# Attention and two MLPs on one core: gate and value products of two token chunks formed from seven block products

## Chip, cores and metric

The kernel runs on one core of a Trainium2 chip. The metric is device time in microseconds (us). TensorE (PE) multiplies, VectorE (DVE) and ScalarE (ACT) read its results from PSUM, GpSimd (POOL) works in SBUF alone, SyncE (SP) issues the loads and stores.

## What is computed

Windowed attention with four sink columns over 2 x 8 heads x 768 positions, then an MLP, then a gated MLP, over 1536 tokens of width 512.

```python
def _moe_ref(x, w_in, w_out):            # d_ff = 2048
    h = x @ w_in
    g = h * (1.0 / (1.0 + np.exp(-1.702 * h)))
    return (g @ w_out).astype(np.float32)

def _moe2_ref(x, w_gate, w_val, w_out):  # d_ff = 1536
    gate = 1.0 / (1.0 + np.exp(-(x @ w_gate)))
    val = x @ w_val
    return (gate * val @ w_out).astype(np.float32)

def reference(**kwargs):
    ...
    attn_out = _attn_ref(**attn_kwargs)
    x = np.ascontiguousarray(attn_out.transpose(0, 2, 1, 3)).reshape(B * S, H * D)
    x = _moe_ref(x=x, **moe_kwargs)
    return _moe2_ref(x=x, **moe2_kwargs)
```

## The kernel before

The tokens are cut into three chunks of 512 columns (chunk 0, 1, 2). For each chunk four phases follow: **up** (16 products of `w_in` tiles with x), **down1** (16 products that add the hidden tiles up to y, four PSUM banks), **gate and value** (12 pairs of products of y) and **down2** (12 products into four output banks). A product has four parts, one for each 128 rows of the inner width, and each part is three matmuls of 512 columns (`product`: high x high, high x low, low x high), since each f32 operand is split in a high and a low part. So a chunk has 68 products, 272 parts (the code counts them with q, one slot a part) and 816 matmuls.

Every engine runs the same count of q, and at each q a helper says what it does there; within an engine the order is fixed, and semaphores tie the engines together. ACT makes the high part of the weights (`weights_high`, L459, 1024 columns at a time), squashes with tanh (`squash`, L519) and copies high parts (`g_high` L473, `y_high` L523). POOL makes the low part of the weights (`weights_low`, L411). DVE multiplies gate and value (`gate`, L680) and makes low parts (`g_low` L685, `y_low` L689). SP loads weights, nine steps of two products ahead.

Attention is cut in 96 units (a head of a tile of 128 tokens). The first 32 are done ahead of chunk 0. The units of chunk 1 run beside the products of chunk 0, and those of chunk 2 beside chunk 1: `slot_base` puts unit n at q = 7n, with a gap where y is split. In a unit PE makes scores (L785), DVE masks (L607), ACT takes exponents (L465), DVE normalises (L631 to L646), PE transposes two units later (L795, L796) into one bank, ACT and DVE split the transposed probabilities (`pt_hi` L485, `pt_lo` L618), and PE weighs the values (L823). A transpose waits for the `pt_lo` of the unit before it. When the second batch begins (unit 48), DVE makes its sink columns (`k_sinks`, L591 and L593), and the scores of unit 48 wait for them.

## Time and profile before

| | |
|---|---|
| time, median of 3 runs | 702.9 us (702.66 to 704.64) |
| the profiled execution | 701.92 us, of which the span is 700.1 us |
| granted TensorE clock, mean | 0.998 |
| PE busy | 680.4 us, 97% of the span |
| DVE, ACT, POOL busy | 345.2, 355.8, 397.1 us |

The page gives each engine's busy time, then the span in 40 slices, then the chain of work that ended last. Matmuls overlap, so that the time of one is read from the start of one to the start of the next, not from its duration.

### The profile page before, as it was taken

How to read it: one execution, taken by the hardware profiler on the slowest of the kernel's cores; microseconds unless marked ns; L12 is line 12 of the kernel's file. 1: busy time of each engine (PE TensorE's matmuls, PEld its weight loads, DVE VectorE, ACT ScalarE, POOL GpSimd, SP SyncE). 2: the span in 40 equal slices, each digit the busy share in tenths (PEclk: the TensorE clock that was granted, in tenths of full speed). 3: DMA queues.
4: the chain of work that ended last, by engine and by line, in shares of the span. 5: the costliest groups of instructions: out<-in, count | busy, mean ns of one | idle time of the engine just before them, and what ended most of it. 6: DMA issues, size and time to landing. Idle time of an engine off the chain costs nothing.

```text
span 700.1 us, 10744 instructions
## 1 busy us (share of the span) xinstructions
PE 680.4 (97%) x3634; PEld 562.8 (80%) x3634; DVE 345.2 (49%) x881; ACT 355.8 (51%) x728; POOL 397.1 (57%) x495
## 2 busy tenths in 40 slices
PE   7878999999999999999999999999999999999998
PEld 6767888887788888888888788888888888788886
DVE  7687456665645464365757555545322322211231
ACT  4888456565555555456565455545433443332331
POOL 6566455677366465565766664644555667554540
PEclk9999999999999999999999999999999999999999
DMA  6624333332323432433133233222242223222001
GB/s 175 197 84 129 147 128 99 121 108 89 120 95 103 136 98 85 150 121 133 66 133 121 91 107 121 78 74 91 89 152 91 91 100 111 90 91 93 28 1 60
DMA packets 26390, 73.41 MB, mean 105 GB/s; under 512 B 3904, under 2 KB 3904, under 8 KB 26336
## 3 DMA queue, kind: packets, MB, share of 16 engines
q1 hardware_dynamic: 26016, 72.20, 30.8%
q10 hardware_dynamic: 320, 0.52, 0.3%
q8 instruction: 29, 0.48, 0.3%
q14 instruction: 25, 0.20, 0.1%
HBM read 69.57 MB, written 3.15 MB: 104 GB/s over the span
## 4 chain that ended last, share of the span: by engine, by line
PE 88%; DVE 1%; issue 1%; ACT 0%; ACTq 0%
PE ps L838 22%; PE ps L840 22%; PE ps L839 22%; PE ps L920 5%; PE ps L922 5%; PE ps L921 5%; PE ps L823 1%; PE ps L824 1%; PE ps L785 1%; PE ps L825 1%; PE ps L786 1%; PE ps L795 1%; PE ps L796 1%; PE ps L832 1%; DVE x_lo L689 0%
## 5 line engine op out<-in xcount | busy, mean ns | idle before, releaser
L411 POOL TENSOR_TENSOR w_lo<-w_raw,w_hi 128x256 fp32r<-128x256 f32 x408 | 313.5, 800 | 225.5 <-ACT w_hi L459 224.6
L838 PE MATMUL ps<-x_hi,w_hi 128*128 128x512 f32 (+2 forms) x488 | 195.0, 400 | 1.1 <-DVE x_lo L689 1.1
L839 PE MATMUL ps<-x_lo,w_hi 128*128 128x512 f32 (+2 forms) x488 | 189.4, 388 | 0.0
L840 PE MATMUL ps<-x_hi,w_lo 128*128 128x512 f32 (+2 forms) x488 | 189.4, 388 | 0.0
L459 ACT ACTIVATE w_hi<-w_raw 128x1024 fp32r<-128x1024 f32 x102 | 107.9, 1058 | 110.3 <-PE ps L840 90.2
L680 DVE SCALAR_TENSOR_TENSOR g_raw<-g_raw,ps 128x512 f32<-128x512 f32 x84 | 57.8, 688 | 140.9 <-PE ps L840 78.5
L685 DVE TENSOR_TENSOR g_lo<-g_raw,g_hi 128x512 fp32r<-128x512 f32 x84 | 73.5, 875 | 86.3 <-ACT g_hi L473 86.0
L840 PEld LDWEIGHTS ps<-x_hi,w_lo 128*128 128x128 f32 x488 | 91.6, 188 | 19.2
L838 PEld LDWEIGHTS ps<-x_hi,w_hi 128*128 128x128 f32 x488 | 91.7, 188 | 16.3 <-DVE x_lo L689 2.4
L519 ACT ACTIVATE g_raw<-ps 128x512 f32<-128x512 f32 x84 | 50.1, 597 | 105.3 <-PE ps L840 105.1
L839 PEld LDWEIGHTS ps<-x_lo,w_hi 128*128 128x128 f32 x488 | 92.0, 189 | 14.0
L838 PE MATMUL ps<-g_hi,w_hi 128*128 128x512 f32 x192 | 77.4, 403 | 0.0
L840 PE MATMUL ps<-g_hi,w_lo 128*128 128x512 f32 x192 | 75.1, 391 | 0.0
L839 PE MATMUL ps<-g_lo,w_hi 128*128 128x512 f32 x192 | 75.1, 391 | 0.0
L473 ACT ACTIVATE g_hi<-g_raw 128x512 fp32r<-128x512 f32 x84 | 52.3, 623 | 37.8 <-PE ps L922 24.7
L465 ACT ACTIVATE probs<-scores,neg_max 128x260 f32<-128x260 f32 x96 | 48.5, 506 | 29.6 <-DVE neg_max L607 29.4
L920 PE MATMUL ps<-w_hi,g_hi 128*128 128x512 f32 x144 | 57.0, 396 | 0.0
L921 PE MATMUL ps<-w_lo,g_hi 128*128 128x512 f32 x144 | 56.1, 390 | 0.0
L922 PE MATMUL ps<-w_hi,g_lo 128*128 128x512 f32 x144 | 56.1, 390 | 0.0
L607 DVE CUSTOM_DVE_ANT_0 scores<-ps,masks 128x260 f32<-128x260 f32 x96 | 40.5, 423 | 25.0 <-PE ps L786 24.8
L392 POOL TENSOR_TENSOR k_lo<-k_raw,k_hi 128x512 fp32r<-128x512 f32 x23 | 30.3, 1317 | 29.6 <-ACT k_hi L445 29.6
L840 PEld LDWEIGHTS ps<-g_hi,w_lo 128*128 128x128 f32 x192 | 36.0, 188 | 7.8
(81 smaller groups left out, 971.6 us busy)
## 6 DMA issues: line engine op xcount, KB each, us to landing
w_raw<-in_w SPq DMA_DIRECT2D x102, 512.0 KB, 3.3
q_raw<-in_q_t SPq DMA_DIRECT2D x48, 128.0 KB, 3.6
...
k_sink_raw<-in_k_sink SPq DMA_DIRECT2D x4, 8.0 KB, 3.1
```

The lines of the kernel that those rows point to most:

```text
L411: pool.tensor_tensor(w_lo[:, slot, at:at + part], w_raw[:, slot, at:at + part], w_hi[:, slot, at:at + part].bitcast(F32), ALU.subtract).th ...
L459: act.activation(w_hi[:, slot, :], w_raw[:, slot, :], ACT.Copy).then_inc(w_hi_ready, 1)
L473: act.activation(g_hi[:, g % G_RING, :], g_raw[:, slot_of(g), :], ACT.Copy).then_inc(g_hi_done, 1)
L519: act.activation(g_raw[:, slot_of(g), :], ps[:, bank, :], ACT.Tanh, scale=0.851 if f < F1 else 0.5).then_inc(squash_done, 1)
L680: dve.scalar_tensor_tensor(g_raw[:, slot, :], g_raw[:, slot, :], 1.0, ps[:, bank, :], ALU.add, ALU.mult).then_inc(gate_done, 1)
L685: dve.tensor_tensor(g_lo[:, at, :], g_raw[:, slot_of(g), :], g_hi[:, at, :].bitcast(F32), ALU.subtract).then_inc(g_ready, 1)
L838: pe.matmul(ps[:, bank, to], hi, act_hi, start=first, stop=False, skip_group_check=True)
L839: pe.matmul(ps[:, bank, to], hi, act_lo, start=False, stop=False, skip_group_check=True)
L840: return pe.matmul(ps[:, bank, to], lo, act_hi, start=False, stop=last, skip_group_check=True)
L920: pe.matmul(bank, hi, w_hi[:, slot, at], start=f == 0, stop=False)
L921: pe.matmul(bank, hi, w_lo[:, slot, at], start=False, stop=False)
L922: last = pe.matmul(bank, lo, w_hi[:, slot, at], start=False, stop=f == F2 - 1)
```

## The change

Chunks 1 and 2 lose their own gate-and-value phases. After chunk 0 is complete, chunk 1 does up and down1, then chunk 2 does up and down1, then one joint phase makes gate and value of both chunks, then both down2 phases follow.

In the joint phase a **step** s (12 of them; gates are even, values odd) covers two tiles of 128 outputs and both chunks. Seen as 2 x 2 blocks (two output tiles by two halves of the width, two halves by two chunks), it has seven block products p = 1 to 7 (Strassen's scheme in Winograd's form) in place of eight. A block product is two parts, six matmuls. Products 1 and 2 take y of chunk 1; the others take five **terms** T1, T2, T3, T4 and B22, made of y of both chunks, each two tiles of 512 columns with high and low part. The weights of a step have seven blocks of 256 columns: three from memory and four sums (`wide_sums`, DVE). Products 1, 6, 5, 3 add up in one bank, which ACT copies out after 1, 6 and 5 (`joint_copy`); DVE adds the copies to the banks of 2 and 7 (`joint_sum`: C11, C22, C21). Banks come in pairs by s, so a product of s waits for those of s-2 to be read.

Attention of chunks 1 and 2 is one row of 64 units, with 46/8 = 5.75 slots a unit in place of 7. `k_sinks` of the second batch is moved from the normalising of unit 47 to its masking. Loads of 512 KB: 66 + 12 + 12 in place of 102.

The diff, cut to its core:

```diff
-HOLE, AFTER_HOLE = 18, 4 * GATED + 6
...
+HOLE, HOLE_WIDTH = 21, 10
 OFF_SCORE, OFF_TRANSPOSE, OFF_WEIGH = 0, 1, 2
 OFF_NORMALISE, OFF_MASK, OFF_PT_LOW = 0, 1, 3
 OFF_PT_HIGH, OFF_EXPONENT, OFF_X, OFF_SPLIT = 2, 2, 3, 3
...
-    return 7 * n if n < HOLE else AFTER_HOLE + 7 * (n - HOLE)
...
-    if c == NCH - 1:
-        return []
...
-    return [(off, n) for n in range(CHUNK_UNITS + W_LAG) for off in range(4) if slot_base(n) + off == q]
...
+    return 46 * n // 8 + (HOLE_WIDTH if n >= HOLE else 0)
...
+T2, T1, T3, B22, T4 = range(5)
...
+TERM = {6: T2, 7: T3, 5: T1, 3: B22, 4: T4}
...
+def joint_order():
+    order = [(0, 1), (0, 2), (1, 1), (0, 6), (1, 2), (0, 5), (0, 7)]
+    for s in range(1, JOINT):
+        order += [(s, 1), (s, 2)] if s > 1 else []
+        order += [(s - 1, 3), (s, 6), (s - 1, 4), (s, 7), (s, 5)]
+    return order + [(JOINT - 1, 3), (JOINT - 1, 4)]
+ORDER = joint_order()
+C11, C22, C12, C21 = range(4)
...
+def sums_beside(s, p):
+    if p == 2:
+        return ([(s - 1, C22)] if s > 1 else []) + [(s, C11)]
+    if p == 3:
+        return [(s, C22)] if s in (0, JOINT - 1) else []
+    return [(s, C21)] if p == 4 else []
...
+        def wait_consumed(eng, s, made):
+            eng.wait_ge(joint_gated if s % 2 else joint_squashed, 4 * (s // 2) + made + 1)
...
+            def wide_low(s):
...
+                    raw = w_raw[:, slot, at + 2 * P:at + 4 * P] if at < 6 * P else w_raw[:, SUM_SLOTS[s % 2], at - 6 * P:at - 4 * P]
+                    pool.tensor_tensor(w_lo_wide[:, wide, at:at + 2 * P], raw, w_hi_wide[:, wide, at:at + 2 * P].bitcast(F32),
+                                       ALU.subtract).then_inc(wide_ready, 1)
...
+            def fourth_term():
+                pool.wait_ge(y_raw_ready, KT)
+                for k in range(2):
+                    pool.wait_ge(t_made, 2 * T2_MADE + k + 1)
+                    pool.tensor_tensor(t_raw[:, T4, k, :], y_raw[:, 2 + k, :], t_raw[:, T2, k, :], ALU.subtract).then_inc(t4_made, 1)
+                for k in range(2):
+                    pool.wait_ge(t_hi_ready, 2 * T4 + k + 1)
+                    pool.tensor_tensor(t_lo[:, T4, k, :], t_raw[:, T4, k, :], t_hi[:, T4, k, :].bitcast(F32), ALU.subtract).then_inc(t4_ready, 1)
             qk_low_parts(1)
...
+                        if u % GROUP == 2:
+                            v_low_parts(u // GROUP + 1)
+            for s in range(JOINT):
+                wide_low(s)
...
+            def wide_high(s):
+                slot, wide = RAW_SLOTS[s % 3], WIDE_SLOTS[s % 3]
...
+                else:
+                    act.wait_ge(joint_done, PLACE[s - 3, 4])
+                act.activation(w_hi_wide[:, wide, 0:6 * P], w_raw[:, slot, 2 * P:8 * P], ACT.Copy).then_inc(wide_hi_ready, 1)
+                act.wait_ge(wide_summed, 4 * s + 4)
+                act.activation(w_hi_wide[:, wide, 6 * P:WIDE], w_raw[:, SUM_SLOTS[s % 2], :], ACT.Copy).then_inc(wide_hi_ready, 1)
...
+            def t_high(term, k):
+                if term == B22:
+                    act.wait_ge(y_summed, KT * NCH)
...
+                    source = t_raw[:, term, k, :]
+                act.activation(t_hi[:, term, k, :], source, ACT.Copy).then_inc(t_hi_ready, 1)
...
+            def joint_copy(s, p):
+                act.wait_ge(joint_done, PLACE[s, p])
...
+                    wait_consumed(act, s - 2, C22)
+                to = {1: copied1, 6: copied6, 5: copied5}[p]
+                act.activation(to[:, s % 2, :], ps[:, Y_JOINT[s % 2], :], ACT.Copy).then_inc(joint_copied, 1)
...
+            def joint_squash(s, made):
+                if made == C12:
+                    act.wait_ge(joint_done, PLACE[s, 3])
+                else:
+                    act.wait_ge(joint_summed, SUMMED[s, made])
...
...
+            for k in range(2):
+                t_high(T2, k)
+            for s, p in ORDER:
+                if p in (1, 6, 5):
+                    joint_copy(s, p)
+                for beside in {(0, 1): [T1], (0, 6): [T3, B22], (0, 5): [T4]}.get((s, p), []):
+                    for k in range(2):
+                        t_high(beside, k)
+                if p == (6 if s else 5) and s % 2 == 0:
+                    joint_squash(s, C11)
+                if p == 3 and s % 2 == 0:
+                    joint_squash(s, C22)
+                    joint_squash(s, C12)
+                if p == 7:
+                    if s % 2 == 1:
+                        joint_squash(s - 1, C21)
+                if p == 5 and s + 2 < JOINT:
...
+            def wide_sums(s):
...
+                s1, s2, s3, s4 = (made[:, 2 * P * n:2 * P * n + 2 * P] for n in range(4))
+                wait_load(dve, STEPS + s)
+                if s < 2:
+                    dve.wait_ge(w_ready, W_PARTS * (STEPS - 1 + s))
+                else:
+                    dve.wait_ge(wide_ready, 7 * (s - 1))
+                dve.tensor_tensor(s1, a21, a22, ALU.add).then_inc(wide_summed, 1)
+                dve.tensor_tensor(s3, a11, a21, ALU.subtract).then_inc(wide_summed, 1)
+                dve.wait_ge(wide_summed, 4 * s + 1)
+                dve.tensor_tensor(s2, s1, a11, ALU.subtract).then_inc(wide_summed, 1)
+                dve.wait_ge(wide_summed, 4 * s + 3)
+                dve.tensor_tensor(s4, a12, s2, ALU.subtract).then_inc(wide_summed, 1)
...
+            def t_make(term, k):
+                if term == T1:
+                    dve.wait_ge(y_summed, KT * 2 + k + 1)
+                    dve.wait_ge(y_raw_ready, KT)
+                    a, b = ps[:, Y_BANKS[k], :], y_raw[:, k, :]
+                elif term == T2:
+                    dve.wait_ge(y_summed, KT * 2 + 2 + k + 1)
+                    dve.wait_ge(t_made, 2 * T1_MADE + k + 1)
+                    a, b = ps[:, Y_BANKS[2 + k], :], t_raw[:, T1, k, :]
+                else:
+                    dve.wait_ge(t_made, 2 * T2_MADE + k + 1)
+                    a, b = t_raw[:, T2, k, :], y_raw[:, k, :]
+                dve.tensor_tensor(t_raw[:, term, k, :], a, b, ALU.subtract).then_inc(t_made, 1)
...
+            def t_low(term, k):
+                dve.wait_ge(t_hi_ready, 2 * term + k + 1)
+                source = ps[:, Y_BANKS[2 + k], :] if term == B22 else t_raw[:, term, k, :]
+                dve.tensor_tensor(t_lo[:, term, k, :], source, t_hi[:, term, k, :].bitcast(F32), ALU.subtract).then_inc(t_ready, 1)
...
+            def joint_sum(s, made):
+                if made == C11:
+                    dve.wait_ge(joint_copied, COPIED[s, 1])
+                    dve.wait_ge(joint_done, PLACE[s, 2])
+                    bank = ps[:, V_JOINT[s % 2], :]
+                    dve.tensor_tensor(bank, bank, copied1[:, s % 2, :], ALU.add).then_inc(joint_summed, 1)
+                elif made == C22:
+                    dve.wait_ge(joint_copied, COPIED[s, 5])
...
+                    dve.wait_ge(joint_done, PLACE[s, 7])
+                    to = copied5[:, s % 2, :]
+                    dve.tensor_tensor(to, ps[:, Z_JOINT[s % 2], :], to, ALU.add).then_inc(joint_summed, 1)
...
+                    dve.wait_ge(joint_copied, COPIED[s, 6])
...
                         normalise(u - N_LAG)
-                        if u - N_LAG + 1 == TPS * H:
-                            k_sinks(1)
-                    if off == OFF_MASK and n < CHUNK_UNITS:
+                    if off == OFF_MASK and n < LATE_UNITS:
                         dve.wait_ge(scored, u + 1)
                         dve.wait_ge(exponents, u - 1)
                         mask_and_max(u)
-                    if off == OFF_PT_LOW and 0 <= n - T_LAG < CHUNK_UNITS:
+                        if u + 1 == TPS * H:
+                            k_sinks(1)
+                    if off == OFF_PT_LOW and 0 <= n - T_LAG < LATE_UNITS:
                         pt_low(u - T_LAG)
                     if off == OFF_X and n >= W_LAG and (u - W_LAG) % GROUP == GROUP - 1:
                         x_low((u - W_LAG) // GROUP)
                         if u - W_LAG + 1 == TPS * H:
...
+            for term in (T1, T2):
+                for k in range(2):
+                    t_make(term, k)
+            for k in range(2):
+                t_low(T2, k)
+            for k in range(2):
+                t_low(T1, k)
+            for k in range(2):
+                t_make(T3, k)
+            for term in (T3, B22):
+                for k in range(2):
+                    t_low(term, k)
+            for s, p in ORDER:
+                for made_in, made in sums_beside(s, p):
+                    joint_sum(made_in, made)
+                    if made_in % 2 == 1:
+                        joint_gate(made_in, made)
+                if p == 3 and s % 2 == 1:
+                    joint_gate(s, C12)
+                    if s == JOINT - 1:
+                        g_low(ALONE_G + 2)
+                if p == 6 and s < JOINT - 2:
+                    wide_sums(s + 2)
+                if (s, p) == (JOINT - 1, 6):
+                    g_low(ALONE_G)
...
+            def joint_product(s, p):
...
+                pe.wait_ge(wide_ready, 7 * s + WEIGHT_PLACE[p])
+                if s == 0 and p in TERM:
+                    pe.wait_ge(t4_ready if p == 4 else t_ready, 2 if p == 4 else 2 * TERM[p] + 2)
+                if s >= 2 and p in (1, 2, 7):
+                    wait_consumed(pe, s - 2, {1: C12, 2: C11, 7: C21}[p])
+                if s == 1 and p in (2, 7):
+                    pe.wait_ge(t_made, 2 * T1_MADE + (1 if p == 2 else 2))
+                if p in (6, 5, 3):
+                    pe.wait_ge(joint_copied, COPIED[s, {6: 1, 5: 6, 3: 5}[p]])
+                if p == 4:
+                    pe.wait_ge(joint_summed, SUMMED[s, C22])
+                for k in range(2):
+                    act_hi, act_lo = joint_operand(p, k)
+                    last = product(bank, lambda w: (w_hi_wide if w is w_hi else w_lo_wide)[:, wide, at + k * P:at + k * P + P], act_hi, act_lo,
+                                   p in (1, 2, 7) and k == 0, p in (3, 2, 4) and k == 1)
+                last.then_inc(joint_done, 1)
...
+                joint_product(s, p)
+            joint_down2(0)
+            joint_product(JOINT - 1, 3)
+            joint_down2(1)
+            joint_product(JOINT - 1, 4)
+            for j in range(2, 2 * F2):
+                joint_down2(j)
```

DVE around `k_sinks` of the second batch (k_hi, k_lo), before. L607 with scores is the masking of a unit, L631 to L646 the normalising of the unit ahead of it.

```order
L618 TENSOR_TENSOR pt_lo<-ps,pt_hi 128x256
L685 TENSOR_TENSOR g_lo<-g_raw,g_hi 128x512
L631 TENSOR_SCALAR guarded<-total 128x1
L637 RECIPROCAL inverse<-guarded 128x1
L644 TENSOR_SCALAR probs_sink<-probs,inverse 128x4
L646 TENSOR_SCALAR probs_n<-probs,inverse 128x256
L591 CAST k_hi<-k_sink_raw 128x8x4
L593 TENSOR_TENSOR k_lo<-k_sink_raw,k_hi 128x8x4
L607 ISA scores,neg_max<-ps,masks 128x260
```

The same place on DVE in the changed kernel (L890 is the masking, L914 the first row of a normalising):

```order
L929 TENSOR_SCALAR probs_n<-probs,inverse 128x256
L890 ISA scores,neg_max<-ps,masks 128x260
L890 ISA neg_max 128x1
L874 CAST k_hi<-k_sink_raw 128x8x4
L876 TENSOR_TENSOR k_lo<-k_sink_raw,k_hi 128x8x4
L901 TENSOR_TENSOR pt_lo<-ps,pt_hi 128x256
L1032 TENSOR_TENSOR g_lo<-g_raw,g_hi 128x512
L914 TENSOR_SCALAR guarded<-total 128x1
```

The two k rows moved from behind the normalising of unit 47, next to the masking of unit 48, to a place ahead of it, behind the masking of unit 47.

DVE where chunk 2 goes from down1 to gate and value, before, with what each row waits for (L685 is a low part of down1, L689 the low part of y, L680 a gate):

```order
L680 SCALAR_TENSOR_TENSOR g_raw<-g_raw,ps 128x512 [waits hidden_done,squash_done]
L685 TENSOR_TENSOR g_lo<-g_raw,g_hi 128x512 [waits g_hi_done] x14
L689 SCALAR_TENSOR_TENSOR x_lo<-ps,x_hi 128x512 [waits y_hi_ready] x4
L680 SCALAR_TENSOR_TENSOR g_raw<-g_raw,ps 128x512 [waits hidden_done,squash_done] x11
L685 TENSOR_TENSOR g_lo<-g_raw,g_hi 128x512 [waits g_hi_done] x2
```

DVE where chunk 2 goes from down1 to the joint phase, changed kernel (L995 makes terms, L1000 their low parts, L1007 is C11, L1012 C22, L1026 a gate, L976 the first row of `wide_sums`; spare_hi holds y of chunk 1 there):

```order
L995 TENSOR_TENSOR t_raw<-ps,spare_hi 128x512 [waits y_raw_ready,y_summed] x2
L995 TENSOR_TENSOR t_raw<-ps,t_raw 128x512 [waits t_made,y_summed] x2
L1000 TENSOR_TENSOR t_lo<-t_raw,t_hi 128x512 [waits t_hi_ready] x4
L995 TENSOR_TENSOR t_raw<-t_raw,spare_hi 128x512 [waits t_made] x2
L1000 TENSOR_TENSOR t_lo<-t_raw,t_hi 128x512 [waits t_hi_ready] x2
L1000 TENSOR_TENSOR t_lo<-ps,t_hi 128x512 [waits t_hi_ready] x2
L1007 TENSOR_TENSOR ps<-ps,t_raw 128x512 [waits joint_done,joint_copied]
L976 TENSOR_TENSOR w_raw<-w_raw 128x256 [waits wide_ready,w_loaded3]
...
L1007 TENSOR_TENSOR ps<-ps,t_raw 128x512 [waits joint_done,joint_copied]
L1026 SCALAR_TENSOR_TENSOR g_raw<-g_raw,ps 128x512 [waits joint_squashed,joint_summed]
L1012 TENSOR_TENSOR spare_lo<-ps,spare_lo 128x512 [waits joint_done,joint_copied]
```

Four rows became fourteen for the terms, and behind them stand C11 of step 0, the four sums of step 2, C11 and a gate of step 1, and only then C22 of step 0.

PE at the same place, before: the first parts of a gate product, each waiting for the low part of y.

```order
L840 MATMUL ps<-g_hi,w_lo 128x512
L838 MATMUL ps<-x_hi,w_hi 128x512 [waits y_ready,w_ready]
L839 MATMUL ps<-x_lo,w_hi 128x512
L840 MATMUL ps<-x_hi,w_lo 128x512
L838 MATMUL ps<-x_hi,w_hi 128x512 [waits y_ready]
```

PE in the changed kernel, the first row alone of products (0,5), (0,7), (0,3), (1,6) and (0,4), written as (s,p):

```order
L1228 MATMUL ps<-t_hi,w_hi 128x512 [waits joint_copied,t_ready,wide_ready]
...
L1228 MATMUL ps<-t_hi,w_hi 128x512 [waits t_ready,wide_ready]
...
L1228 MATMUL ps<-t_hi,w_hi 128x512 [waits joint_copied,t_ready,wide_ready]
...
L1228 MATMUL ps<-t_hi,w_hi 128x512 [waits joint_copied,wide_ready]
...
L1228 MATMUL ps<-t_hi,w_hi 128x512 [waits joint_summed,t4_ready,wide_ready]
```

The wait for y became waits for terms, for ACT's copies and, at (0,4), for C22 from DVE.

## Rows read from the trace of the kernel before

**Rows 1.** The page: span, busy time, granted clock by slices, chain by engine.
```profile
span 700.1 us, 10744 instructions
PE 680.4 (97%) x3634; PEld 562.8 (80%) x3634; DVE 345.2 (49%) x881; ACT 355.8 (51%) x728; POOL 397.1 (57%) x495
...
PEclk9999999999999999999999999999999999999999
...
PE 88%; DVE 1%; issue 1%; ACT 0%; ACTq 0%
```
**Rows 2.** Stretches of chunk 2 and the tail: stretch, length, busy of each engine.
```profile
598.00:664.00 66.00, 65.62 (x290) 54.00 (x289) 11.11 (x16) 21.58 (x28) 34.37 (x48) 1.00 0.23 79
...
696.80:700.10 3.30, 0.00 (x0) 0.00 (x0) 0.69 (x1) 0.00 (x0) 0.00 (x0) 0.99 0.69 255
```
**Rows 3.** Waits of PE from 78 us on: in total, times, longest.
```profile
PE ps L838 <- DVE x_lo L689: 1.1, 3, 0.4
PE ps L785 <- issue: 1.0, 1, 1.0
```
**Rows 4.** Timeline (start, length), chunk 2 from down1 to gate and value.
```profile
597.58 0.39 PE L839 MATMUL ps<-g_lo,w_hi 128*128 128x512 f32 x1
597.80 0.39 PE L840 MATMUL ps<-g_hi,w_lo 128*128 128x512 f32 x1
598.03 0.39 PE L838 MATMUL ps<-x_hi,w_hi 128*128 128x512 f32 x1
...
599.25 0.58 ACT L523 ACTIVATE x_hi<-ps 128x512 fp32r<-128x512 f32 x1
...
599.84 0.39 PE L840 MATMUL ps<-x_hi,w_lo 128*128 128x512 f32 x1
599.87 0.69 DVE L689 SCALAR_TENSOR_TENSOR x_lo<-ps,x_hi 128x512 fp32r<-128x512 f32 x1 [0.99 <-ACT x_hi L523]
600.61 0.50 PE L838 MATMUL ps<-x_hi,w_hi 128*128 128x512 f32 x1 [0.38 <-DVE x_lo L689]
600.95 0.39 PE L839 MATMUL ps<-x_lo,w_hi 128*128 128x512 f32 x1
```
**Rows 5.** Timeline around the second batch's sink columns.
```profile
162.84 0.39 PE L840 MATMUL ps<-g_hi,w_lo 128*128 128x512 f32 x1
...
163.98 0.19 DVE L593 TENSOR_TENSOR k_lo<-k_sink_raw,k_hi 128x32 fp32r<-128x32 f32 x1
164.27 0.36 PE L785 MATMUL ps<-k_hi,q_hl 128*128 128x260 f32 x1 [1.04 <-issue]
```
**Rows 6.** Groups by shape, 511 to 664 us: count, busy us, mean ns, idle before.
```profile
L680 DVE SCALAR_TENSOR_TENSOR g_raw<-g_raw,ps 128x512 f32<-128x512 f32 x27 | 18.6, 688 | 82.2 <-PE ps L840 51.4 <-ACT g_raw L519 30.8
...
L459 ACT ACTIVATE w_hi<-w_raw 128x1024 fp32r<-128x1024 f32 x28 | 29.6, 1058 | 38.9 <-PE ps L840 38.6
L519 ACT ACTIVATE g_raw<-ps 128x512 f32<-128x512 f32 x28 | 16.7, 598 | 44.6 <-PE ps L840 44.6
...
L411 POOL TENSOR_TENSOR w_lo<-w_raw,w_hi 128x256 fp32r<-128x256 f32 x112 | 87.0, 808 | 66.5 <-ACT w_hi L459 66.5
```
**Rows 7.** Queries by tile: duration in ns, min/median/max.
```profile
L685 DVE TENSOR_TENSOR g_lo<-g_raw,g_hi x84: 677/816/1714, 119.1 to 689.4; 128x512 fp32r<-128x512 f32 x84
...
L646 DVE TENSOR_SCALAR probs_n<-probs,inverse x64: 340/883/912, 81.2 to 482.8; 128x256 f32<-128x256 f32 x64
```
**Rows 8.** POOL at 128x512, 79 to 511 us, as Rows 6.
```profile
L392 POOL TENSOR_TENSOR k_lo<-k_raw,k_hi 128x512 fp32r<-128x512 f32 x14 | 18.7, 1335 | 11.5 <-ACT k_hi L445 11.5
```
**Rows 9.** Timeline: a transpose, its split, the next transpose.
```profile
258.33 0.27 PE L795 MATMUL ps<-ident,probs_n 128*128 128x128 f32 x1
...
258.75 0.38 ACT L485 ACTIVATE pt_hi<-ps 128x256 fp32r<-128x256 f32 x1 [0.19 <-PE ps L796]
...
261.82 0.41 DVE L618 TENSOR_TENSOR pt_lo<-ps,pt_hi 128x256 fp32r<-128x256 f32 x1
...
263.76 0.27 PE L795 MATMUL ps<-ident,probs_n 128*128 128x128 f32 x1
```

More of the change, by code:

```diff
@@ L55, in slot_base, with parts_at, where @@
 def slot_base(n):
-    return 7 * n if n < HOLE else AFTER_HOLE + 7 * (n - HOLE)
-def parts_at(c, q):
-    if c == NCH - 1:
-        return []
-    return [(off, n) for n in range(CHUNK_UNITS + W_LAG) for off in range(4) if slot_base(n) + off == q]
+    return 46 * n // 8 + (HOLE_WIDTH if n >= HOLE else 0)
+def parts_at(q):
+    return [(off, n) for n in range(LATE_UNITS + W_LAG) for off in range(4) if slot_base(n) + off == q]
+def where(i):
+    c = sum(i >= first for first in FIRST_TILE) - 1
+    return c, i - FIRST_TILE[c]
@@ new lines, in split_beside, with y_beside @@
+    return None
+def y_beside(i, k):
+    c, r = where(i - 1 if k == 0 else i)
+    return (c, (k - 1) % KT) if r == GATED - 1 and c < 2 and i < ALONE else None
+JOINT = F2
+WIDE = 7 * 2 * P
+RAW_SLOTS, SUM_SLOTS, WIDE_SLOTS, OUT_SLOTS = (1, 2, 3), (4, 0), (1, 2, 0), (2, 3, 4, 0, 1)
+OUT_STEPS = F2
+LOAD_SLOTS = [i % RING for i in range(STEPS)] + [RAW_SLOTS[i % 3] for i in range(JOINT)] + [OUT_SLOTS[i % RING] for i in range(OUT_STEPS)]
+WEIGHT_AT = {1: 256, 2: 512, 3: 1536, 4: 0, 5: 768, 6: 1024, 7: 1280}
@@ L139, in build @@
         g_lo = sb("g_lo", [P, G_RING, CH], F32R)
+        attention_at_byte = nc.sbuf_base + -nc.sbuf_base % 32
         q_raw = sb("q_raw", [P, H, P])
@@ L586, in _ @@
+            for j in range(2 * F2):
+                c, f = divmod(j, F2)
+                if j + 2 < 2 * F2:
+                    g_high(ALONE_G + j + 2)
+                for b in ([j + 1] if j in (2, 3) else [j // 2 + 3] if j % 2 == 0 and 4 <= j < 2 * (OUT_STEPS - 3) else []):
+                    out_weights_high(b)
+                if f == F2 - 1:
+                    copy_even(c + 1, 0)
+                    copy_even(c + 1, 2)
         @block.vector
@@ L769, in _ @@
+            for j in range(2 * F2):
+                c, f = divmod(j, F2)
+                if 3 <= j + 2 < 2 * F2:
+                    g_low(ALONE_G + j + 2)
+                if f == F2 - 1:
+                    copy_odd(c + 1, 1)
+                    copy_odd(c + 1, 3)
         @block.tensor
```

552 lines of the change are left out of this document (375 added, 177 removed).

## Prediction, made before the changed kernel ran

> **What bounds the kernel now.** I read the page first. PE is busy for 680.4 of 700.1 us at full granted clock, and the chain that ended last is 88% PE [rows 1]. PE's list of waits after 78 us holds two entries, together 2.1 us [rows 3], while DVE, ACT and POOL are idle for a third to a half of the span. So from there on time is a count of matmuls times the time from one start to the next, and another engine matters only where it makes PE wait.
>
> The timeline gives the price: 597.58, 597.80, 598.03, so 0.227 us a matmul of 512 columns [rows 4]. The stage of gate and value confirms it over a long stretch: 66.0 us for 288 matmuls with 0.65 us of waiting in it [rows 2, 4], (66.0 - 0.65)/288 = 0.227.
>
> **What the change removes.**
>
> *Products.* Gate and value of two chunks are 2 x 24 products x 12 = 576 matmuls. After: 12 steps x 7 x 6 = 504. The order of instructions shows the same 72 less, and no other matmul added. 72 x 0.227 = **16.3 us off**, all of it on the path, since PE has next to no idle time to lose it in. The Trainium skill (TensorE: Matmul & The Clock Gate, Back-to-back issue gap) gives about 131 ns as the sustained spacing at 512 columns; by that the saving would be an estimated 9.4 us. The trace has 227 ns in every stage here, so the sum stays with the row.
>
> *Two waits for y.* After the first part of gate, PE starts at 600.61 where 600.07 was due, and the next start is 0.11 late: 0.65 us, because the fourth low part of y ends at 600.56, behind a weight copy on ACT [rows 4]. There are three of these [rows 3]. Chunk 0 keeps its own; in chunk 1 y is now split under the up products of chunk 2 (its banks are wanted 2.7 us apart, ACT's two copies of 0.60 take 1.2 each); in chunk 2 it gives way to the terms, priced below. **1.3 us off.**
>
> *The sink columns.* At 162.84 a matmul starts, the next, the scores of unit 48, at 164.27: 1.43 less 0.23 is 1.2 us of waiting. The page calls it "issue", but DVE's `k_lo` ends at 164.17, just ahead [rows 5], and these scores wait for it. Moved behind the masking of unit 47, it has nearly five slots, over 3 us, before they come. **1.2 us off.**
>
> **What it adds.** Durations: a DVE operation of 512 columns with one side in PSUM 0.69; an ACT copy or tanh of 512 columns 0.60, of 1024 1.06 and so about 0.80 for 768; POOL 0.81 for 256 columns [rows 6], 1.33 for 512 [rows 8]. A DVE operation with two SBUF inputs is not so plain: `g_lo` takes 0.68 to 1.71 with the middle at 0.82, and at 256 columns the nearest row is 0.34 to 0.91 [rows 7]; I take 0.82 beside POOL and 0.69 where POOL rests, and for a sum of 256 columns 0.43, half of 0.82 and a little, as the nearer row by kind.
>
> *Start of the joint phase.* Let 0 be the time at which its first product can start; a product is 6 x 0.227 = 1.36 us, and its result is out some 0.25 later (0.39 - 0.23 of the last matmul and a tenth). DVE makes T1 and T2 from -1.8 to 1.05, as the banks of y come. ACT splits T2 to 1.7, copies (0,1) to 2.35, splits T1 to 3.65. DVE's low parts: T2 to 2.7, T1 to 4.6, then makes T3 to 6.0. PE meanwhile does (0,1), (0,2), (1,1) to 4.1, then (0,6), (1,2), (0,5), which find T2 and T1 ready. ACT, after the copy of (0,6) at 6.3, splits T3 to 7.6; DVE ends its low part at 8.4. (0,7) was due at 8.2, so it is 0.3 late. B22 follows at 9.8, in time for (0,3). Then DVE's order bites: C11 of step 0 to 10.5, four sums to 12.2, C11 and gate of step 1 to 13.6, and only then C22 of step 0, to 14.3. (0,4) waits for that, and was due at 12.6: 1.75 late. (1,5) then finds its copy at 16.2, due 17.1. Together **2.0 us on**. POOL's T4, queued ahead of the low weights of step 2, ends at 12.7, the first of those weights at 13.5 and (2,1) comes after 18: covered. Low end: all SBUF operations at 0.68 and sums at 0.34 give 1.1. High end: eight at 1.25 instead of 0.82 and the sums of step 2 at 0.91 add 3.4 + 1.9 = 5.3, so 7.5 with the rest.
>
> *Each later step.* PE has 42 x 0.227 = 9.5 us a step. DVE: 4 x 0.43 + 3 x 0.69 + 2 x 0.69 = 5.2. ACT: three copies and two tanh 3.0, weights 1.9, together 4.9 on average. POOL 7 x 0.81 = 5.7, less than the 8 x 0.81 for two products of both chunks before. The tightest place: ACT copies (s-1,5) to 0.85, the two weight parts to 2.8, then (s,1) to 3.5, and (s,6) needs it at 4.1: 0.6 of slack. The others have 1.9 and more. So **0**.
>
> *End of the joint phase.* Products (11,3) and (11,4) are set between the first down2 products of 2.7 us, which hide their copies and sums; the third product's low parts are queued 3 us ahead. The banks of chunks 1 and 2 are apart. **0**. The tail (3.3 us, [rows 2]) has the same four copies and stores. Stores of chunk 1 now stand behind all loads on SP, and chunk 2's copies wait for them: 12 products, 33 us, lie between.
>
> *Attention.* The work is the same, so PE's share is too. What shrinks is the slack. The tightest unit I found: transposed at 258.33, split late on DVE at 261.82 to 262.23, next transpose at 263.76, 1.53 us of slack [rows 9]. The seven slots took 5.43 us, 0.78 each. Closer by 1.25 slots it loses 1.0; where the step is 5 slots, 1.55, all of it. Busier queues can eat a little more: from 0 to 0.6 us at each of ten tight units, 0 to 6 us. Since nothing waits at seven slots [rows 3], I take **0.5 us on**.
>
> **The sum.** Against the profiled execution, 701.92: - 16.3 - 1.3 - 1.2 + 2.0 + 0.5 = 685.6. That execution lies 1.0 under the median of the runs, 702.9, so I predict 686.5.
>
> **Rivals.**
>
> *A dearer start.* DVE's SBUF operations meet POOL at every turn. `g_lo` varies by 2.5 times while operations with a PSUM side stay at 0.69 [rows 6, 7], as if it waited at times for most of a POOL instruction. Were that so for each of the eight term operations, the high end above, 7.5 for 2.0, gives **692**. Against it: POOL is idle from 4 to 10 us by my count. The Trainium skill (SBUF — State Buffer, SBUF: two separate sides) says that DVE and GpSimd share one pair of ports by an exclusive lock held for a whole instruction, also against a DVE operation with two SBUF inputs; the spread of `g_lo` agrees with it.
>
> *Attention squeezed.* Ten or so units lose 0.6 each: 6 for 0.5, also **692**. For it: 1.53 us is the slack with chunk 0's own down2, and more units now lie there. Against it: most have 3 us and more left.
>
> *Every step late, slower than before.* ACT starts the second weight part of s+1 at 1.65 us into step s only if DVE's four sums are done; behind it stands the copy of (s,1). With 0.6 of slack, PE begins to wait once those sums end later than 2.2 us into the step, and the whole saving, 18.8 us, is gone when twelve steps are 1.6 late each, sums ending at 3.8. At 1.7 us late each the time is 686.5 + 12 x 1.7 = **707**. Against it: by the chain above the sums end near 7 us into the step before, 5 us ahead of that point, and even at 0.91 and 0.69 DVE has 7.6 of 9.5 us.
>
> *A little less late*, 1.3 us a step: 686.5 + 15.6 = **702**, no change. That the saving is not made at all is ruled out by the order: 72 matmuls are gone.
>
> **How the numbers follow.** Forecast 686.5 with 0.72; dearer start 0.11; attention squeezed 0.09; every step late 0.05; a little less late 0.03. About 0.3% (2.1 us) is what a measurement of this kernel can tell from no change, so faster 0.92, same 0.03, slower 0.05. The range: with the start at 1.1 and attention at 0 the sum is 685.1, and 2 us below that for what I priced too high, 683. Above, both 692 cases lie inside, and a part of each together: 694. Left out is the case of late steps and a joint worst case, some 0.12.
>
> **What would show it.** After: PE's waits should name products of the joint phase near its start alone, about 2 us, (0,4) the largest, with a C22 sum of DVE behind it; no wait at the scores of unit 48; one wait for y in place of three; 0.227 us a matmul in the joint phase, about 115 us for its 504. Wrong would be: waits of ACT's copies at each step, a spacing over 0.23 in the joint phase, or `pt_lo` waits all along chunk 0.

## The result and the profile after

The changed kernel takes 694.1 us (692.3 to 694.9, four runs) beside 702.8 for the kernel before, timed with it: ratio 0.987, interval 0.985 to 0.988. It is 8.7 us faster, where 16.3 were forecast; the time lies at the upper end of the range, 694. The profiled execution is one of 694.76, its span 693.0.

The page after (first line: span; then busy time of each engine; granted clock in 40 slices; the chain that ended last), for [rows 1]:

```profile
span 693.0 us, 10838 instructions
PE 667.6 (96%) x3562; PEld 550.7 (79%) x3562; DVE 406.5 (59%) x975; ACT 375.0 (54%) x774; POOL 399.6 (58%) x487
...
PEclk9999999999999999999999999999998999999999
...
PE 81%; DVE 5%; issue 2%; ACT 1%; DVEq 0%; ACTq 0%
```

PE has 3562 matmuls for 3634, the 72 that the sum took off. But its busy time fell by 12.8 us, not 16.3: some matmuls took longer. One slice of the clock, which begins at 519.75 (30 x 693.0/40), shows an 8 where before had only 9. And DVE's share of the chain rose from 1% to 5%.

PE's waits from 78 us on (in total, times, longest), for [rows 3]:

```profile
PE ps L1228 <- DVE spare_lo L1012: 3.7, 1, 3.7
PE ps L1228 <- DVE g_raw L963: 0.8, 1, 0.8
PE ps L1309 <- DVE g_raw L963: 0.6, 1, 0.6
PE ps L1185 <- DVE pt_lo L901: 0.6, 1, 0.6
PE ps L1228 <- DVE g_lo L1032: 0.3, 1, 0.3
```

The entries for y and for the second batch's sink columns are gone; the forecast had kept one for y. What came: 3.7 us where C22 (L1012) is waited for, two waits for a gate (L963), one for a transpose's split (L901), one for a low part (L1032).

Three stretches of the joint phase (stretch, length, busy time and count of PE, PEld, DVE, ACT, POOL, clock, DMA):

```profile
502.50:519.20 16.70, 12.91 (x56) 10.09 (x55) 16.52 (x21) 10.33 (x18) 10.17 (x10) 0.97 0.09 31
519.20:526.00 6.80, 6.80 (x18) 5.37 (x19) 3.48 (x5) 2.09 (x4) 3.40 (x4) 0.57 0.25 81
526.00:620.00 94.00, 94.00 (x417) 77.81 (x416) 58.99 (x83) 43.99 (x70) 53.81 (x67) 1.00 0.18 64
```

The third line is what the change was forecast to be: 94 us without a gap, 94.0/415 = 0.227 us a matmul (415 start in it; the count takes in those that only touch it). The first has the wait, with DVE busy for 16.5 of 16.7 us. The second, right behind the wait, has 18 matmuls in 6.8 us at a mean granted clock of 0.57: part of it lies at the lower of the clock's two levels (1.2 and 2.4 GHz).

All engines at (0,4), start and length, idle time ahead in brackets:

```profile
512.37 2.74 POOL L588 TENSOR_TENSOR t_lo<-t_raw,t_hi 128x512 fp32r<-128x512 f32 x2 [5.08 <-ACT t_hi L747]
512.76 1.20 DVE L976 TENSOR_TENSOR w_raw<-w_raw 128x256 f32<-128x256 f32 x1
513.88 1.51 DVE L977 TENSOR_TENSOR w_raw<-w_raw 128x256 f32<-128x256 f32 x1
515.07 1.77 POOL L578 TENSOR_TENSOR w_lo<-w_raw,w_hi 128x256 fp32r<-128x256 f32 x2
515.16 0.39 PE L1230 MATMUL ps<-t_hi,w_lo 128*128 128x512 f32 x1
515.31 0.95 DVE L979 TENSOR_TENSOR w_raw<-w_raw 128x256 f32<-128x256 f32 x1
516.30 0.83 DVE L981 TENSOR_TENSOR w_raw<-w_raw 128x256 f32<-128x256 f32 x1
517.05 0.69 DVE L1007 TENSOR_TENSOR ps<-ps,t_raw 128x512 f32<-128x512 f32 x1
517.77 0.69 DVE L1026 SCALAR_TENSOR_TENSOR g_raw<-g_raw,ps 128x512 f32<-128x512 f32 x1
518.37 0.68 DVE L1012 TENSOR_TENSOR spare_lo<-ps,spare_lo 128x512 f32<-128x512 f32 x1
519.20 0.76 PE L1228 MATMUL ps<-t_hi,w_hi 128*128 128x512 f32 x1 [3.65 <-DVE spare_lo L1012]
519.77 0.63 PE L1229 MATMUL ps<-t_lo,w_hi 128*128 128x512 f32 x1
520.19 0.63 PE L1230 MATMUL ps<-t_hi,w_lo 128*128 128x512 f32 x1
...
525.19 0.39 PE L1230 MATMUL ps<-t_hi,w_lo 128*128 128x512 f32 x1
525.42 0.39 PE L1228 MATMUL ps<-t_hi,w_hi 128*128 128x512 f32 x1
```

DVE's order is the forecast one: sums (L976 to L981), C11 and gate of step 1, then C22 of step 0. The sums are not of the forecast size: from 512.76 to 517.13, 4.4 us for 1.7. They lie beside POOL's low parts of T4 (L588) and of the weights (L578). After the wait the starts are 0.42 us apart (519.77 to 520.19); at 525.19 they are 0.23 apart again. Below I count a wait from starts: from the last matmul ahead of it, 515.16, to the second one behind it, 519.77, are 4.61 us, less 2 x 0.227, so 4.15. The profile's 3.65 is the idle time alone.

*A common mark.* The profiled executions differ ahead of 78 us, in a part that the change leaves alone:

```profile
79.70 0.34 PE L1175 MATMUL ps<-k_hi,q_hl 128*128 128x260 f32 x1
```

These are the scores of unit 32 in the kernel after. Before they start at 78.02, and in the kernels below between 77.65 and 80.45. I count from them to the span's end, which is free of that: before 700.1 - 78.02 = 622.1, after 693.0 - 79.70 = 613.3. All terms of the prediction lie behind the mark, so it forecast 622.1 - 16.3 = 605.8. That leaves 7.5 us to explain.

### The profile page after: what moved, and what is told of

Read it like the earlier page. It is cut to its first block, busy times and chain, and to the rows that moved or that the text cites. A ratio compares the mean times of both kernels' runs of the same rounds, so it can differ in the third digit from the quotient of the medians.

```text
span 693.0 us, 10838 instructions
## 1 busy us (share of the span) xinstructions
PE 667.6 (96%) x3562; PEld 550.7 (79%) x3562; DVE 406.5 (59%) x975; ACT 375.0 (54%) x774; POOL 399.6 (58%) x487
## 4 chain that ended last, share of the span: by engine, by line
PE 81%; DVE 5%; issue 2%; ACT 1%; DVEq 0%; ACTq 0%
PE ps L1228 20%; PE ps L1229 20%; PE ps L1230 20%; PE ps L1309 5%; PE ps L1310 5%; PE ps L1311 5%; PE ps L1213 1%; PE ps L1214 1%; PE ps L1215 1%; DVE t_lo L1000 1%; PE ps L1176 1%; PE ps L1175 1%; PE ps L1185 1%; PE ps L1186 1%; DVE g_lo L1032 1%
## 5 line engine op out<-in xcount | busy, mean ns | idle before, releaser
L1228 PE MATMUL ps<-x_hi,w_hi 128*128 128x512 f32 (+2 forms) x344 | 138.1, 401 | 0.0
L1230 PE MATMUL ps<-x_hi,w_lo 128*128 128x512 f32 (+2 forms) x344 | 133.4, 388 | 0.0
L1229 PE MATMUL ps<-x_lo,w_hi 128*128 128x512 f32 (+2 forms) x344 | 133.3, 388 | 0.0
L1032 DVE TENSOR_TENSOR g_lo<-g_raw,g_hi 128x512 fp32r<-128x512 f32 x76 | 66.7, 880 | 74.3 <-ACT g_hi L682 74.2
L578 POOL TENSOR_TENSOR w_lo<-w_raw,w_hi 128x256 fp32r<-128x256 f32 x84 | 68.0, 844 | 50.0 <-ACT w_hi L650 48.5
L640 ACT ACTIVATE w_hi<-w_raw 128x1024 fp32r<-128x1024 f32 x66 | 69.7, 1056 | 43.3 <-PE ps L1230 38.7
L963 DVE SCALAR_TENSOR_TENSOR g_raw<-g_raw,ps 128x512 f32<-128x512 f32 x60 | 41.2, 686 | 63.2 <-ACT g_raw L729 53.1
L1230 PEld LDWEIGHTS ps<-x_hi,w_lo 128*128 128x128 f32 x344 | 64.6, 188 | 13.4
L1229 PEld LDWEIGHTS ps<-x_lo,w_hi 128*128 128x128 f32 x344 | 64.9, 189 | 8.9
L1228 PEld LDWEIGHTS ps<-x_hi,w_hi 128*128 128x128 f32 x344 | 64.7, 188 | 8.9
L729 ACT ACTIVATE g_raw<-ps 128x512 f32<-128x512 f32 x60 | 35.8, 597 | 63.3 <-PE ps L1230 63.1
L1228 PE MATMUL ps<-t_hi,w_hi 128*128 128x512 f32 x120 | 48.1, 401 | 3.8 <-DVE spare_lo L1012 3.7
L890 DVE CUSTOM_DVE_ANT_0 scores<-ps,masks 128x260 f32<-128x260 f32 x96 | 40.5, 423 | 15.0 <-PE ps L1176 14.7
```

Of the source, the lines that this page charges most:

```text
L578: pool.tensor_tensor(w_lo_wide[:, wide, at:at + 2 * P], raw, w_hi_wide[:, wide, at:at + 2 * P].bitcast(F32), ALU.subtract).then_inc(wide_r ...
L640: act.activation(w_hi[:, slot, :], w_raw[:, slot, :], ACT.Copy).then_inc(w_hi_ready, 1)
L1032: dve.tensor_tensor(g_lo[:, at, :], source, g_hi[:, at, :].bitcast(F32), ALU.subtract).then_inc(g_ready, 1)
L1228: pe.matmul(ps[:, bank, to], hi, act_hi, start=first, stop=False, skip_group_check=True)
L1229: pe.matmul(ps[:, bank, to], hi, act_lo, start=False, stop=False, skip_group_check=True)
L1230: return pe.matmul(ps[:, bank, to], lo, act_hi, start=False, stop=last, skip_group_check=True)
```

## The experiments

"To the end" is the time from the common mark to the span's end in the profiled execution; the medians are of four runs unless said. Each experiment was timed beside the kernel before, whose median lay between 702.5 and 703.3 in these sets; where two kernels differ by little, I compare what each gained on the before beside it. L numbers are one to three higher than in after where an edit adds lines.

**1. C22 of step 0 made ahead of the sums.** On DVE it goes right behind C11 of step 0.

```diff
     if p == 2:
-        return ([(s - 1, C22)] if s > 1 else []) + [(s, C11)]
+        return ([(s - 1, C22)] if s > 1 else []) + [(s, C11)] + ([(0, C22)] if s == 0 else [])
     if p == 3:
-        return [(s, C22)] if s in (0, JOINT - 1) else []
+        return [(s, C22)] if s == JOINT - 1 else []
```

> The changed kernel with one order changed on DVE: C22 of step 0 stands right behind C11 of step 0, ahead of the four sums of step 2. Theory A (the 3.8 us wait of product (0,4) is DVE's order, and the half clock behind it a second price of the same wait, together 7 us): (0,4) waits under 0.5 us. But ACT then still holds the copy of (1,6) behind the second weight part of step 2, which waits for the sums, so (1,5) waits 2 to 3 us in its place; whether the clock falls there is open. Time 688 to 692 against 694. Rival B ((0,4) waits for T4 of POOL, not for C22): the wait at (0,4) stays at 3 us or more, 694.

Measured: 688.4, before 702.5, ratio 0.980 (0.978 to 0.981); to the end 609.2. PE's list has, for the 3.7 us entry,

```profile
PE ps L1228 <- ACT spare_lo L759: 1.6, 1, 1.6
PE ps L1228 <- ACT t_raw L759: 0.4, 1, 0.4
```

(0,4) waits for nothing any more. The clock does not fall: 1.00 granted from 519.20 to 526.00. The new 1.6 is (1,5), for a copy of ACT, which stood behind the weight parts of step 2, and those behind DVE's sums. So the queue on DVE was the cause of the wait at (0,4), and some of it came back two products later.

**2. The same, and ACT's high weight parts of step 2 behind the copy of (1,6).**

```diff
-                if p == 5 and s + 2 < JOINT:
+                if p == 5 and 0 < s < JOINT - 2:
                     wide_high(s + 2)
+                if (s, p) == (1, 6):
+                    wide_high(2)
```

> As the run before, and on ACT the weight parts of step 2 stand behind the copy of (1,6). Theory A: no wait over 0.7 us behind (0,7) in the joint phase, no stretch at half clock there, 7 us less than the changed kernel: 687. Rival C (the work on DVE is only pushed on, and product (2,1) or (2,6) waits for the weights instead): a wait of 2 us or more in step 2, 690 to 692. Rival D (the loss is not in the start of the joint phase at all): 693 to 694.

Measured: 688.4, ratio 0.980 (0.978 to 0.982); to the end 607.9. The two lines became

```profile
PE ps L1230 <- ACT t_raw L759: 0.5, 1, 0.5
PE ps L1230 <- ACT spare_lo L759: 0.2, 1, 0.2
```

By the trace the wait went, 1.3 us; by the medians nothing is seen, and the time is 1.4 above the 687 expected. Rival C's wait in step 2 did not come. The part ahead of the mark is 1.2 us longer in this profiled execution than in that of experiment 1 (79.40 and 78.18), about as much as the edit gave.

**3. The wait filled with 16 matmuls whose result is overwritten.** They stand ahead of (0,4), on a bank that nothing needs then; they add no wait.

```diff
+                if (s, p) == (0, 4):
+                    for _ in range(16):
+                        pe.matmul(ps[:, 1, :], x_hi[:, 0, CH:CH + P], x_hi[:, 0, tokens(1)], start=True, stop=True)
                 pe.wait_ge(wide_ready, 7 * s + WEIGHT_PLACE[p])
```

> The changed kernel with 16 extra matmuls of 512 columns into a free bank ahead of product (0,4), 3.6 us of work that fills its wait; their result is overwritten unread. Theory A, its second half (the wait costs 3.8 us, and the half clock behind it about 3 us more): C22 comes when it came, (0,4) starts no later than before, the matmuls behind it are 0.227 apart and not 0.427, 691 against 694. Rival E (the clock falls for another reason, or costs nothing on the path): 694 or more.

Measured: 691.2 (690.7 to 691.8), ratio 0.984 (0.982 to 0.985); to the end 610.6.

```profile
514.44 3.79 PE L1347 MATMUL ps<-x_hi 128*128 128x512 f32 x16
517.45 0.68 DVE L1012 TENSOR_TENSOR spare_lo<-ps,spare_lo 128x512 f32<-128x512 f32 x1
518.28 0.47 PE L1228 MATMUL ps<-t_hi,w_hi 128*128 128x512 f32 x1
518.59 0.40 PE L1229 MATMUL ps<-t_lo,w_hi 128*128 128x512 f32 x1
```

(0,4) starts as late as in after, since C22 ends as late. What changed is the second line of the three stretches: no fall of the clock behind the wait, 1.00 granted from 519.20 to 526.00. 694.1 - 691.2 = 2.9 us by the medians (2.6 by the gains on before), 2.7 to the end; the trace of after gives 12 matmuls at 0.427 for 0.227, and one at 0.307, 2.5 us. So that is a cost of its own, on top of the wait.

**4. POOL starts on T4 once DVE's low parts are done.**

```diff
                 pool.wait_ge(y_raw_ready, KT)
+                pool.wait_ge(t_ready, 8)
                 for k in range(2):
```

> The changed kernel with one wait more on POOL: it forms T4 only when all low parts of the other terms are made, so that POOL is idle while DVE makes them. Theory F (DVE's operations with two SBUF inputs are slowed by POOL): the low parts of T2, T1 and T3 take 0.69 us in place of 1.2, C22 of step 0 comes about 2 us sooner, (0,4) waits under 2.5 us, 689 to 692. Rival G (they are slow for themselves, or by PE and ACT): the low parts stay at 1.2, T4 comes later, 694 to 696.

Measured: 693.8, ratio 0.987 (0.985 to 0.989); to the end 614.2. A miss on the time and a hit on the means. The six low parts of DVE, count, busy time and mean ns, in after (first) and here, with the idle time ahead behind the last bar:

```profile
L1000 DVE TENSOR_TENSOR t_lo<-t_raw,t_hi 128x512 fp32r<-128x512 f32 x6 | 6.1, 1069 | 0.1
```
```profile
L1001 DVE TENSOR_TENSOR t_lo<-t_raw,t_hi 128x512 fp32r<-128x512 f32 x6 | 4.0, 706 | 2.0 <-ACT t_hi L748 2.0
```

With POOL at rest the same instruction takes 706 ns for 1069; the 1069 is a mean of 0.68 to 1.78 us. But the 2 us were then spent waiting for ACT, and T4's work moved into the sums:

```profile
511.06 1.20 DVE L977 TENSOR_TENSOR w_raw<-w_raw 128x256 f32<-128x256 f32 x1
...
515.14 1.37 DVE L982 TENSOR_TENSOR w_raw<-w_raw 128x256 f32<-128x256 f32 x1
```

From 511.06 to 516.51, 5.5 us for the four, and (0,4) waits 5.3 us (4.76 of it idle) with the lower clock behind it, 0.62 granted from 519.20 to 526.00. Holding POOL in the wrong place only moves the contention. That asks for the next one.

**5. POOL makes the low parts of T4 once the four sums of step 2 are done.**

```diff
+                pool.wait_ge(wide_summed, 12)
                 for k in range(2):
                     pool.wait_ge(t_hi_ready, 2 * T4 + k + 1)
```

> The changed kernel with one wait more on POOL: the low parts of T4, and the weights of step 2 behind them, wait until DVE's sums of step 2 are made, so that POOL is idle beside these sums. It measures the four sums alone. Theory F (DVE with two SBUF inputs is slowed by POOL): the four take 0.35 to 0.45 us each, 1.7 in all, in place of 4.4; C22 is made 2.5 us sooner; product (0,4) then waits for T4's low parts and starts about 1.5 to 2 us sooner than in the changed kernel. Rival G (a sum of 256 columns costs 1.1 us by itself): 4.4 us again, and a later (0,4).

> The kernel of e5 (after, with POOL's low parts of T4 held until DVE has made its twelfth sum), now timed. If the 4.15 us wait at (0,4) comes mostly from the sums beside POOL and half clock comes behind it, as e5's one profile says, this is 2.3 us of waiting less and 2.5 us of half clock less than after: 694.1 - 4.8 = 689.3, between 688 and 690. If e5's 687.86 was luck of one run, it lies at 692 to 694.

Measured: 687.9 in a single run; in four more, 689.9 (688.0 to 691.0), ratio 0.981 (0.979 to 0.983), inside the second expectation's 688 to 690; to the end 608.4 in both profiled executions. In the first of the two:

```profile
510.77 0.42 DVE L977 TENSOR_TENSOR w_raw<-w_raw 128x256 f32<-128x256 f32 x1
...
511.89 0.42 DVE L982 TENSOR_TENSOR w_raw<-w_raw 128x256 f32<-128x256 f32 x1
...
512.40 2.52 POOL L589 TENSOR_TENSOR t_lo<-t_raw,t_hi 128x512 fp32r<-128x512 f32 x2 [7.08 <-DVE w_raw L982]
...
513.57 0.68 DVE L1013 TENSOR_TENSOR spare_lo<-ps,spare_lo 128x512 f32<-128x512 f32 x1
...
515.01 0.47 PE L1229 MATMUL ps<-t_hi,w_hi 128*128 128x512 f32 x1 [1.45 <-POOL t_lo L589]
```

The sums take 0.42, as the prediction priced them; C22 ends at 514.25, and (0,4) now sits idle 1.45 us for T4 itself, with full clock behind it (1.00 from 502.50 to 526.00). DVE's order is untouched. (0,4) was due at 513.41, so the order alone leaves C22 0.84 us late, less than the forecast's 1.75; in after it is 3.66 late (519.05, due 515.39). The difference, 2.8 us, is POOL beside the sums.

**6. The kernel before with the attention's steps as close as after, nothing else.**

```diff
-HOLE, AFTER_HOLE = 18, 4 * GATED + 6
+HOLE, HOLE_WIDTH = 21, 10
...
-    return 7 * n if n < HOLE else AFTER_HOLE + 7 * (n - HOLE)
+    return 46 * n // 8 + (HOLE_WIDTH if n >= HOLE else 0)
```

> The kernel before with the spacing of the attention units alone taken from the change (5.75 slots, gap of 10 at unit 21), all else as before. Theory H (the 2.6 us of waiting in chunk 0 of the changed kernel comes from the closer units, which pile up on DVE ahead of a gate or a split that PE waits for): waits of PE of 0.6 us or more appear at the transpose near 87 us, at the first down1 product and at the first down2 product, in chunk 0 and again in chunk 1, 3 to 5 us in all, time 704 to 707 against 702.8. Rival I (the waits come from the other phase order, SP or the k_sinks move): no new wait, 702 to 703.5.

Measured: 705.6 (nine runs) beside 703.3, ratio 1.0032 (1.0020 to 1.0045): 2.2 us dearer. To the end, in the one profiled execution, it is 626.5 for 622.1, 4.4 dearer.

```profile
PE ps L785 <- issue: 1.9, 1, 1.9
PE ps L838 <- DVE g_raw L680: 1.7, 2, 0.9
PE ps L795 <- DVE pt_lo L618: 0.6, 1, 0.6
PE ps L838 <- DVE x_lo L689: 0.4, 1, 0.4
```

Behind the first of these, which ends at 153.50, the clock is low again (stretch, busy times, clock, DMA):

```profile
154.00:157.50 3.50, 3.50 (x15) 2.80 (x14) 2.27 (x8) 1.91 (x5) 0.17 (x1) 0.54 0.40 142
```

The same two kinds of wait as in after: a transpose, and the last gate ahead of down1 (L680, here two times). The sink columns' wait grew, since `k_sinks` still stands at its old place here, and y's shrank. No wait came at the first down2 product, where the expectation had one. That squeezed attention costs waiting is shown; that it costs after just this much is not, since the mixture differs. Nor is it shown whether the clock falls in every run here; the 4.4 of the profiled execution beside the 2.2 of the medians leaves that open.

**7. The kernel before with `k_sinks` at its new place, nothing else.**

```diff
                         normalise(u - N_LAG)
-                        if u - N_LAG + 1 == TPS * H:
-                            k_sinks(1)
...
                         mask_and_max(u)
+                        if u + 1 == TPS * H:
+                            k_sinks(1)
```

> The kernel before with k_sinks of the second batch moved behind the masking of unit 47, all else as before. Theory (the 1.2 us that the page puts down to issue at the scores of unit 48 is the wait for k_sinks): the gap is gone, 701.6 against 702.8. Rival J (it is a hitch of PE's own, code or queue): the gap stays, 702.8.

Measured: 701.5 (twelve runs) beside 703.3 (22 runs), ratio 0.9982 (0.9971 to 0.9993). PE's list keeps only the waits for y; the entry "issue" is gone. To the end 621.0 for 622.1. The prediction's term of 1.2 us stands.

**8. Experiment 2 with wider steps of the attention at the two late gates, and the sums of step 1 one product (four slots) later in down1.**

```diff
-    return 46 * n // 8 + (HOLE_WIDTH if n >= HOLE else 0)
+    return 46 * n // 8 + (4 if 11 <= n < HOLE else 0) + (HOLE_WIDTH if n >= HOLE else 0) + (4 if n >= 37 else 0)
...
-                if k == 3 and i in (ALONE - 6, ALONE - 4):
-                    wide_sums((i - ALONE + 6) // 2)
+                if k == 3 and i in (ALONE - 6, ALONE - 3):
+                    wide_sums((i - ALONE + 6) // 3)
```

> The kernel with both orders of the joint phase changed (C22 of step 0 first on DVE, weight parts of step 2 later on ACT), and two more: the sums of step 1 stand behind the last low part of down1 on DVE, and attention gets two gaps of four slots, so that no unit falls on the last gate before down1 and before down2 in chunk 0. By theories A and H the waits at these three places (0.4, 0.8 and 0.8 us with what they delay, 2.4 in all) go: 686 against 688.4. If the waits come up at other units instead: 688.

Measured: 687.9, ratio 0.978 (0.977 to 0.980); to the end 606.6.

```profile
PE ps L1230 <- DVE t_lo L1002: 1.0, 1, 1.0
```

The waits for the two gates and for `g_lo` are gone. But the later sums push the terms, and PE waits 1.0 us for T3's low part at (0,7). 0.5 us better than experiment 2 by the medians (1.3 by the gains on before, 1.3 to the end), not the 2.4 expected.

**9. Experiment 8 with the sums of step 1 where after has them.**

```diff
-                if k == 3 and i in (ALONE - 6, ALONE - 3):
-                    wide_sums((i - ALONE + 6) // 3)
+                if k == 3 and i in (ALONE - 6, ALONE - 4):
+                    wide_sums((i - ALONE + 6) // 2)
```

> e2 with the wider spacing of the attention slots from f1 and without f1's moved sums. If the two gates at 131 and 268 us are late because a unit's normalising and masking stand ahead of them on DVE, their 1.9 us go as in f1, and the 1.2 us that f1 lost at the terms do not come back: 688.4 - 1.9 = 686.5. If the spacing only moves waiting elsewhere in the attention, it stays at 688.4.

Measured: 687.7 (686.2 to 689.1), ratio 0.979 (0.977 to 0.981); to the end 606.2.

```profile
PE ps L1187 <- DVE pt_lo L903: 0.6, 1, 0.6
PE ps L1230 <- ACT t_raw L759: 0.6, 1, 0.6
PE ps L1230 <- DVE g_lo L1034: 0.3, 1, 0.3
PE ps L1230 <- ACT spare_lo L759: 0.2, 1, 0.2
```

Both gates wait no more, and the terms are in time. To the end it gains 1.7 on experiment 2, for 1.9 expected; by the medians 0.7 (1.2 by the gains on before), which the runs, spread over 3 us in each, leave uncertain. It is the best of the kernels by its trace, 15.4 us under before by the medians, and within 0.4 us of the 605.8 that the prediction set for after.

## Why the prediction was right in kind and wrong in size

Of the sum's five terms, three held. **The products**: 72 matmuls less, 0.227 us each where the joint phase runs [rows 4]. The 131 ns of the Trainium skill (TensorE: Matmul & The Clock Gate, Back-to-back issue gap) showed in no stretch of after either; with it the saving would have been an estimated 9.4 us, near the measured 8.7, but for the wrong reason, as the waits show. **y and the sink columns**: both gone, y's by one wait of 0.65 us more than counted; experiment 7 shows the second alone. What the sum put at nothing, **steps 1 to 11 and the end**, cost nothing: no wait, in 94 us at full pace. The rivals with every step late did not happen.

Two terms were mis-sized, and one was missing:

- **Start of the joint phase, 2.0 forecast.** (0,7) and (0,3) wait 0.38, forecast 0.3. (0,4) waits 4.15, forecast 1.75: **2.4 over**. The step that failed is the price of a sum, 0.43. C11 of step 0, the instruction ahead of them, began 9.4 us into the phase, forecast 9.8. T1's low parts did end 1.1 late (5.7 for 4.6), but the forecast had DVE wait behind them for ACT's split of T3, and that wait took the lateness up. Then the four took 4.4 for 1.7. The price was half of `g_lo`'s median [rows 7]. `g_lo` takes 0.69 where POOL rests, so its 0.82 holds 0.13 of waiting; halved, the price has next to no waiting in it, while a sum of 256 columns alone takes 0.42 (experiment 5). The prediction had all it needed: it had POOL at T4 until 12.7 and the sums between 10.5 and 12.2, that is, all inside POOL's work, and its list of prices had 0.91 for 256 columns as the upper end. A sum took up to 1.51, so up to 1.09 of waiting, most of a POOL instruction of 512 columns (1.33, [rows 8]). The rival "dearer start" had the right mechanism and put it at the wrong instructions: of the term operations the six low parts took 1.07 on average, between the forecast's 0.82 and the rival's 1.25, and delayed nothing by more than the 0.38; its 0.91 for the sums was the part that counted, and too low. The Trainium skill (SBUF — State Buffer, SBUF: two separate sides) says that a DVE operation with two SBUF inputs and one of GpSimd block each other for a whole instruction, and experiments 4 and 5 agree with it: 1069 and 706 ns, 1.1 and 0.42 us.
- **The clock, not in the sum: 2.5 over.** Behind the wait of 4.15 us, 13 matmuls run wholly or in part at the lower level, and experiment 3 shows 2.6 to 2.9 us for it. Nothing in the rows of before from 78 us on shows a fall, and the longest idle time there is 1.0 [rows 3]; the prediction should have said that a wait longer than any row shows may have a price that no row shows. The idle times in experiments 1 and 5 (1.6 and 1.45 us) carry no such cost; the one of 1.9 us in experiment 6 does.
- **Attention, 0.5 forecast, 3.35 measured: 2.85 over, less y's 0.65.** The prediction looked for the units that are tight by their transposes, [rows 9]; one of those waits came (0.8 us with the start behind it). The others are at the ends of phases, where PE wants the last gate or low part at once. A gate reads a PSUM bank that the next phase's first products write again, so these wait for it. In after:

```profile
130.17 0.85 DVE L929 TENSOR_SCALAR probs_n<-probs,inverse 128x256 f32<-128x256 f32 x1
130.95 0.41 DVE L890 CUSTOM_DVE_ANT_0 scores<-ps,masks 128x260 f32<-128x260 f32 x1
...
131.29 0.68 DVE L963 SCALAR_TENSOR_TENSOR g_raw<-g_raw,ps 128x512 f32<-128x512 f32 x1
...
132.03 0.50 PE L1228 MATMUL ps<-g_hi,w_hi 128*128 128x512 f32 x1 [0.85 <-DVE g_raw L963]
...
133.61 0.35 DVE L929 TENSOR_SCALAR probs_n<-probs,inverse 128x256 f32<-128x256 f32 x1
```

A unit's normalising (L929) and masking (L890) now fall between the last product of a phase (up here, gate and value at 268) and its gate. It costs 1.1 us here and 0.9 ahead of down2 at 268. Experiment 6 brings the first of the two into the kernel before by the spacing alone, and experiments 8 and 9 take both away. POOL has a part in it that the prediction did not count and no experiment measured alone: L929 takes 0.85 at 130.17, where POOL's `w_lo` runs from 130.14 to 133.45, and 0.35 at 133.61, behind it; at 266.32 the row ahead of it, `probs_sink`, takes 0.88 beside POOL for 0.23 at 133.47. So 0.5 to 0.65 us of each late gate may be the same contention. The last, 0.5 us ahead of the joint phase, is a low part that stands behind the sums of step 1; experiment 8 took it away and lost more.

Together 2.4 + 2.5 + 2.2 = 7.1 of the 7.5 us. The 0.4 left I could not place. By the medians the gap is as large, 694.1 - 686.5 = 7.6. So the products did bring their 16.3 us, and near half of that was lost again at a few small places, nearly all of them waits on DVE's queue or what follows from one. With two orders of instructions and the attention's spacing mended (experiment 9) the stretch behind the mark is as long as the prediction had it. That the time of after still lies inside the range is in part luck: its upper end, 694, stood for a part of each of the dearer start and the squeezed attention, and both came, but a third of what was lost, the clock, was in neither.

Open is why the profiled executions differ by up to 2.8 us ahead of the mark. The clock has a part in it: the first matmuls start 0.43 us apart, the lower level, until 4.3 to 7.5 us, and there are more such stretches up to 40 us in some executions. But of the four without any between 12 and 40 us, one is at 77.65 and one at 79.40. No experiment was made for it.
